# Token rows stored by partition and slot, gate and token kept as one record, and the third expert's loads held

### Which function is being tuned?

```python
# attention: q, k, v are (4, 8, 576, 64), w_phi is (64, 128)
def phi(x):
    proj = np.einsum('bhsd,df->bhsf', x, w_phi)
    proj = proj - np.max(np.abs(proj), axis=-1, keepdims=True)
    return np.concatenate([np.exp(proj), np.exp(-proj)], axis=-1)
q_p, k_p = (phi(q), phi(k))
kv = np.einsum('bhsf,bhsd->bhfd', k_p, v)
z = np.sum(k_p, axis=2)
x = num / den            # num = q_p @ kv, den = q_p . z + 1e-06
# experts: x is (2304, 512), w1 (8, 512, 1024), w2 (8, 1024, 512)
e_idx = np.argmax(logits, axis=1)
gate_w = probs[np.arange(N), e_idx]
for e in range(E):
    mask = e_idx == e
    h = np.maximum(x[mask] @ w1[e], 0.0)
    out[mask] = gate_w[mask, None] * eom[mask, e, None] * (h @ w2[e])
# feed-forward: w_in (512, 2048), w_out (2048, 512)
h = x @ w_in
return (h * (1.0 / (1.0 + np.exp(-h)))) @ w_out
```

### Which lines change?

Tokens lie in `x_rows` by half, partition and slot, so a group is stored with one DMA, and `tok_b` numbers these places instead of tokens. Gate and token number lie side by side in `rec`, are stored with one DMA into `rec_rows` and gathered together into `rec_t`; the token number in the last column of `y` comes from there. SyncE waits for two y stores before it loads the third expert's chunks. On GpSimd `low_hidden(0)` moves ahead of the second gather, the gathers of the first two records move ahead of the fifth gather of rows, and the first also ahead of `low_hidden(1)`. In `second_tile_up` the last eight products go by half first and chunk second.

```diff
@@ -54,7 +54,7 @@
     NF, NS, NQ = FF // (2 * P), N // (2 * P), 4
     STEPS = SB * NF
     GRANULES = NS * NQ
-    assert N == SB * 2 * HALF_T and NF == 8 and D == 4 * P
+    assert SLOTS == 9 and N == SB * 2 * HALF_T and NF == 8 and D == 4 * P
 
 
 
@@ -78,8 +78,8 @@
     BY_POOL = 3
     assert KD * FE == KF * D == CH // 2 * CW
 
-    x_tok = nc.dram_tensor("x_tok", (N, D), F32, kind="Internal").ap()
-    gate_tok = nc.dram_tensor("gate_tok", (N, 1), F32, kind="Internal").ap()
+    x_rows = nc.dram_tensor("x_rows", (N, D), F32, kind="Internal").ap()
+    rec_rows = nc.dram_tensor("rec_rows", (N, 2), F32, kind="Internal").ap()
     y_sorted = nc.dram_tensor("y_sorted", (NPAD, YROW), F32, kind="Internal").ap()
     h2_rows = nc.dram_tensor("h2_rows", (NS * NQ * P, 4 * 2 * P), F32, kind="Internal").ap()
 
@@ -96,12 +96,11 @@
 
 
         ident = alloc(ctx, "ident", [P, P])
-        gate_t = alloc(ctx, "gate_t", [P, T_MAX])
+        rec_t = alloc(ctx, "rec_t", [P, 2 * T_MAX])
         tab_e = alloc(ctx, "tab_e", [P, T_MAX], I32)
         tab_o = alloc(ctx, "tab_o", [P, T_MAX], I32)
         tab_c = alloc(ctx, "tab_c", [P, E], I32)
         idx = alloc(ctx, "idx", [P, T_MAX], I32)
-        idx_f = alloc(ctx, "idx_f", [P, T_MAX])
 
         ids_f = alloc(ctx, "ids_f", [P, N // P])
         ids = alloc(ctx, "ids", [P, N // P], I32)
@@ -264,6 +263,7 @@
         at_order = kept[:, 128:192].rearrange("p (i e) -> p i e", e=E)
         hot_sum = kept[:, 192:196].bitcast(BF16)
         first_tok = kept[:, 196:205].bitcast(BF16).rearrange("p (a s) -> p a s", a=2)
+        rec = kept[:, 208:208 + 2 * TS].rearrange("p (s a) -> p s a", a=2)
         first_idx, expert_at = ids[:, 0:1], ids[:, E:2 * E]
         tok_at = qT[:].rearrange("p s c t -> p (s c t)").bitcast(BF16)[:, 0:TS * 2 * T_MAX].rearrange("p (a t s) -> p a t s", s=TS, a=2)
 
@@ -409,13 +409,8 @@
             def store_x(g):
                 sp.wait_ge(x_done, 2 * (g + 1))
                 cols = slice(g % H * DH, (g % H + 1) * DH)
-                for b in range(2):
-                    first = (2 * (g // H) + b) * S
-                    at = (QS + 1) * b
-                    sp.dma_start(x_tok[first:first + QS * P, cols].rearrange("(p j) d -> p j d", j=QS),
-                                 xg[g % 2][:, at:at + QS, :]).then_inc(x_stored[g % 2], 16)
-                    sp.dma_start(x_tok[first + QS * P:first + S, cols],
-                                 xg[g % 2][64 * b:64 * (b + 1), QS, :]).then_inc(x_stored[g % 2], 16)
+                rows = x_rows[g // H * (N // 2):(g // H + 1) * (N // 2), cols].rearrange("(p s) d -> p s d", s=SLOTS)
+                sp.dma_start(rows, xg[g % 2][:, :, :]).then_inc(x_stored[g % 2], 16)
 
             def load_group(g, par, qk_there=False):
                 if not qk_there:
@@ -487,18 +482,12 @@
             for g in range(GROUPS - 2, GROUPS):
                 store_x(g)
             sp.wait_ge(gate_ready, 1)
-            gate = per_tok[5][:].rearrange("p (c s) -> p c s", s=SLOTS)
-            gate_rows = gate_tok.rearrange("(c b s) a -> b c (s a)", c=2, b=2)
-            with nc.allow_non_contiguous_dma(reason="one number of a token"):
-                for b in range(2):
-                    sp.dma_start(gate_rows[b, :, 0:QS * P].rearrange("c (p j) -> p c j", j=QS),
-                                 gate[:, :, (QS + 1) * b:(QS + 1) * b + QS]).then_inc(gate_stored, 16)
-                    sp.dma_start(gate_rows[b, :, QS * P:S].rearrange("c p -> p c"),
-                                 gate[64 * b:64 * (b + 1), :, QS]).then_inc(gate_stored, 16)
-
+            sp.dma_start(rec_rows.rearrange("(h p s) a -> p h (s a)", h=2, s=SLOTS),
+                         rec.rearrange("p (h s) a -> p h (s a)", h=2)).then_inc(gate_stored, 16)
             sp.wait_ge(tile_loaded[1], 16)
             for c in range(2, CH):
                 to_ahead(1, c, expert_chunk(second_expert, c))
+            sp.wait_ge(y_stored, 2 * 16)
             with sp.Fori(2, E) as e:
                 expert = sp.value_load(expert_at[0:1, ds(e, 1)], min_val=0, max_val=E - 1)
                 for c in range(CH):
@@ -651,19 +640,22 @@
                 nc.gpsimd.iota(tile_no[:], [[1, T_MAX], [0, TS]], base=0, channel_multiplier=0,
                                allow_small_or_imprecise_dtypes=True)
 
-            def number(half, slots, base, pattern, cm):
-                step(nc.gpsimd.iota(tok_b[64 * half:64 * (half + 1), 0, slots], [[0, pattern[0][1]]], base=base, channel_multiplier=0,
-                                    allow_small_or_imprecise_dtypes=True))
-                step(nc.gpsimd.iota(tok_b[64 * half:64 * (half + 1), 1, slots], pattern, base=0, channel_multiplier=cm,
-                                    allow_small_or_imprecise_dtypes=True))
+            def number_places():
+
+                step(nc.gpsimd.iota(tok_b[:, 0, :].rearrange("p (h s) -> p h s", h=2), [[8 * P, 2], [0, SLOTS]], base=8,
+                                    channel_multiplier=8, allow_small_or_imprecise_dtypes=True))
+                step(nc.gpsimd.iota(tok_b[:, 1, :].rearrange("p (h s) -> p h s", h=2), [[P, 2], [1, SLOTS]], base=-8,
+                                    channel_multiplier=1, allow_small_or_imprecise_dtypes=True))
 
             def number_tokens(bp):
+
                 for b in range(2):
                     at = SLOTS * bp + (QS + 1) * b
                     first = (2 * bp + b) * S
-                    for half in range(2):
-                        number(half, slice(at, at + QS), first + half * 64 * QS, [[1, QS]], QS)
-                    number(b, slice(SLOTS * bp + QS, SLOTS * bp + QS + 1), first + QS * P, [[0, 1]], 1)
+                    step(nc.gpsimd.iota(rec[:, at:at + QS, 1], [[1, QS]], base=first, channel_multiplier=QS,
+                                        allow_small_or_imprecise_dtypes=True))
+                    step(nc.gpsimd.iota(rec[64 * b:64 * (b + 1), SLOTS * bp + QS:SLOTS * bp + QS + 1, 1], [[0, 1]], base=first + QS * P,
+                                        channel_multiplier=1, allow_small_or_imprecise_dtypes=True))
 
             def split_first(c):
 
@@ -704,9 +696,9 @@
             def first_gather():
                 pool.wait_ge(first_idx_ready, 1)
                 for x_st in x_stored:
-                    pool.wait_ge(x_st, 4 * 16 * (H // 2))
+                    pool.wait_ge(x_st, 16 * (H // 2))
                 nc.gpsimd.indirect_dma_start(
-                    out=first_x[:, :], out_offset=None, in_=x_tok[0:N // 2, :],
+                    out=first_x[:, :], out_offset=None, in_=x_rows[0:N // 2, :],
                     in_offset=bass.IndirectOffsetOnAxis(ap=first_idx, axis=0)).then_inc(tile_loaded[0], 16)
 
             def beside_small_steps(g):
@@ -733,9 +725,10 @@
                 elif g == 5:
                     number_tiles()
                 elif g == 6:
-                    number_tokens(0)
+                    number_places()
                 elif g == 7:
-                    number_tokens(1)
+                    for half in range(2):
+                        number_tokens(half)
                 if g == H + 4:
                     first_gather()
                 if g < GROUPS - 1:
@@ -746,14 +739,14 @@
                 if t >= 3:
                     pool.wait_ge(tileT_done, t - 1)
                 nc.gpsimd.indirect_dma_start(
-                    out=xt[t % 2][:, :], out_offset=None, in_=x_tok[:, :],
+                    out=xt[t % 2][:, :], out_offset=None, in_=x_rows[:, :],
                     in_offset=bass.IndirectOffsetOnAxis(ap=idx[:, t:t + 1], axis=0)).then_inc(tile_loaded[t % 2], 16)
 
             def gather_gate(t):
                 if t >= 2:
                     pool.wait_ge(y_moved, t - 1)
                 nc.gpsimd.indirect_dma_start(
-                    out=gate_t[:, t:t + 1], out_offset=None, in_=gate_tok[:, :],
+                    out=rec_t[:, 2 * t:2 * t + 2], out_offset=None, in_=rec_rows[:, :],
                     in_offset=bass.IndirectOffsetOnAxis(ap=idx[:, t:t + 1], axis=0)).then_inc(gate_loaded[t % 2], 16)
 
             def low_rows(t):
@@ -770,17 +763,17 @@
 
             pool.wait_ge(idx_ready, 1)
             for x_st in x_stored:
-                pool.wait_ge(x_st, 4 * 16 * (GROUPS // 2))
+                pool.wait_ge(x_st, 16 * (GROUPS // 2))
             gather(1)
+            low_hidden(0)
             gather(2)
-            low_hidden(0)
             gather(3)
             low_rows(2)
+            pool.wait_ge(gate_stored, 16)
+            gather_gate(0)
+            low_hidden(1)
+            gather_gate(1)
             gather(4)
-            low_hidden(1)
-            pool.wait_ge(gate_stored, 4 * 16)
-            gather_gate(0)
-            gather_gate(1)
             for t in range(1, T_MAX):
                 if t > 1:
                     low_hidden(t)
@@ -1098,8 +1091,8 @@
                     for half in range(2):
```

(18 more changed lines are left out.)

### Where does the old version spend its time?

How to read it: one execution, slowest core, us unless ns; L and a number is a source line. 1 busy time by engine, 2 the same in 40 slices (tenths; PEclk the granted TensorE clock), 3 DMA queues, 4 the chain that set the end, 5 groups by cost and what they waited for, 6 DMA issues and landing times.

```text
span 881.0 us, 19934 instructions
## 1 busy us (share of the span) xinstructions
PE 859.6 (98%) x7258; PEld 776.0 (88%) x7259; DVE 574.0 (65%) x864; ACT 429.7 (49%) x789; POOL 307.4 (35%) x275
## 2 busy tenths in 40 slices
PE   7999999999799999999999999999999999999996
PEld 6888888887688888888888899999999999999996
DVE  4777788787436999616008456632668997888872
ACT  4666665643243334433344567754766634334330
POOL 5575646825455676545554310000000011111110
PEclk9999999999999999999999999999999999999999
DMA  4344446637815777611611057655377644434420
GB/s 114 100 113 107 108 115 199 185 90 129 302 60 185 233 260 250 214 48 41 185 36 60 14 137 187 177 142 140 104 210 198 180 156 141 123 122 141 124 81 36
DMA packets 128322, 122.22 MB, mean 139 GB/s; under 512 B 36672, under 2 KB 103360, under 8 KB 128256
## 3 DMA queue, kind: packets, MB, share of 16 engines
q1 hardware_dynamic: 119920, 103.16, 41.3%
q0 software_dynamic: 4304, 11.30, 4.2%
q10 hardware_dynamic: 4032, 6.86, 2.1%
HBM read 86.40 MB, written 34.89 MB: 138 GB/s over the span
## 4 chain that ended last, share of the span: by engine, by line
PE 90%; SPq 2%; DMA 2%; POOL 2%; issue 1%; DVE 1%; ACT 1%; ACTq 0%; POOLq 0%; DVEq 0%
PE bank L821 23%; PE bank L823 23%; PE bank L822 23%; PE bank L898 4%; PE bank L837 3%; PE bank L851 3%; PE bank L1145 2%; PE bank L816 2%; PE bank L878 1%; PE bank L1046 1%; PE bank L1184 1%; PE bank L871 1%; DMA y_sorted<-y 1%; PE bank L860 1%; DMA gate_t<-gate_tok,idx 1%
## 5 line engine op out<-in xcount | busy, mean ns | idle before, releaser
L804 POOL DMA_INDIRECT out<-temps,ids x18 | 25.1, 1395 | 323.5 <-DVE temps L1964 321.0
L821 PE MATMUL bank<-ops,place 128*128 128x384 f32 (+1 forms) x357 | 119.1, 334 | 0.0
L823 PE MATMUL bank<-ops,place 128*128 128x384 f32 (+1 forms) x357 | 118.3, 331 | 0.0
L822 PE MATMUL bank<-ops,place 128*128 128x384 f32 (+1 forms) x357 | 118.3, 331 | 0.0
L768 POOL TENSOR_TENSOR h_lo<-h_raw,h_hi 128x512 fp32r<-128x512 f32 x48 | 75.2, 1588 | 117.2 <-ACT h_hi L1406 117.2
L1934 DVE CAST w_hi<-ahead 128x1024 fp32r<-128x1024 f32 x56 | 54.0, 965 | 72.8 <-PE bank L823 67.7
L2026 DVE TENSOR_TENSOR temps<-temps,bank 128x384 f32<-128x384 f32 x72 | 39.6, 553 | 74.0 <-PE bank L823 74.0
L1936 DVE TENSOR_TENSOR w_lo<-ahead,w_hi 128x1024 fp32r<-128x1024 f32 x56 | 86.6, 1546 | 1.9
L821 PE MATMUL bank<-place,ops 128*128 128x256 f32 x294 | 83.2, 283 | 0.0
L822 PE MATMUL bank<-place,ops 128*128 128x256 f32 x294 | 83.2, 283 | 0.0
L823 PE MATMUL bank<-place,ops 128*128 128x256 f32 x294 | 83.2, 283 | 0.0
(11 more groups left out here) (275 smaller groups left out, 2215.6 us busy)
## 6 DMA issues: line engine op xcount, KB each, us to landing
ahead<-in_moe_w SPq DMA_DIRECT2D x64, 512.0 KB, 4.6
h_rows<-temps SPq DMA_DIRECT2D x96, 192.0 KB, 2.6
w_raw<-h_rows SPq DMA_DIRECT2D x17, 512.0 KB, 3.8
y_sorted<-y ACTq DMA_DIRECT2D x25, 256.5 KB, 3.3
raw<-h_rows SPq DMA_DIRECT2D x10, 512.0 KB, 3.7
tail<-h_rows SPq DMA_DIRECT2D x9, 512.0 KB, 3.6
qk<-in_k SPq DMA_DIRECT2D x16, 256.0 KB, 2.9
vs<-in_v SPq DMA_DIRECT2D x16, 256.0 KB, 2.9
```

What stands on the lines that cost most here:

```text
L804: nc.gpsimd.indirect_dma_start(out=out[:, :], out_offset=bass.IndirectOffsetOnAxis(ap=ids[:, t:t + 1], axis=0), in_=o_sb[2 * (s % 2) + i], ...
L821: mm(o, left_hi, right_hi, start=first, stop=False, skip_group_check=shared)
L822: mm(o, left_hi, right_lo, start=False, stop=False, skip_group_check=shared)
L823: return mm(o, left_lo, right_hi, start=False, stop=last, skip_group_check=shared)
```

### How fast was the old version?

| | before |
|---|---|
| time, median of 3 runs | 881.28 us (880.9 to 882.95) |
| the profiled execution's own time | 882.75 us |
| its span | 881.0 us |
| TensorE matmul busy | 859.6 us (98%) |
| VectorE busy | 574.0 us (65%) |
| ScalarE busy | 429.7 us (49%) |
| GpSimd busy | 307.4 us (35%) |
| chain that ended last, share of PE | 90% |
| the same, share of SPq | 2% |

### What was expected?

TensorE was taken to bound the kernel, with work for 98% of the span, so only its standstills pay. 881.3 less 6.4 for the expert-stage stall and 0.3 for reordering gave 874.6 us, range 872.8 to 877.4.

### Did it help?

New time over old: 0.9896, so faster.

The changed kernel takes 871.99 us (median of 4 runs, 871.39 to 872.58) against 881.32 us before (880.9 to 882.95): a ratio of 0.9896, 95% interval 0.9877 to 0.9915. That is 9.3 us less, 2.6 us more than forecast. The profiled execution took 872.43 us with a span of 870.5 us; before it was 882.75 and 881.0, so the two traces differ by 10.5 us, a little more than the medians.

The account below looks back on a forecast made before the run.

Parts of the forecast that it names:

- The main cause of the gain: Start of the expert stage: TensorE waits for xt_lo and h_lo behind late gates and a 7.00 us store; 6.4 us.
- the smaller gate store: Ahead of the expert stage: gates stored as 256 pieces instead of 2304, helping the gather land near 216; no separate size.
- the stall: Start of the expert stage: 1.8 us waiting for xt_lo, 3.4 for h_lo, 1.2 from the lower clock; together 6.4 us.
- the reordered steps: Expert stage: the reordered second tile and the earlier low_hidden(0) give perhaps 0.3 us.
- The two waits: Start of the expert stage: TensorE waits 1.8 us for xt_lo and 3.4 us for h_lo, both on one chain.
- the clock: After the expert-stage gap: granted clock 0.90 for 12 us, costing about 1.2 us more.
- the attention term: Attention stage: three fewer store issues a group on SyncE, plus GpSimd's shorter numbering, give 0 to 0.5 us.
- GpSimd's new order: Start of the expert stage: first gate gather goes out 3 us earlier or more, ahead of tile 1's h_lo, landing near 216.
- Tile 0's store: Start of the expert stage: lands by 223 to 226 us against 230.5, leaving under 1 us of waiting for h_lo.
- The slower end that was feared: Expert stage: tile 2's gather lands late behind low_hidden(0), TensorE stands some 3 us, time 884.5 us; slower given 0.03.

### Why was the prediction wrong where it was, and right where it was?

**The main cause of the gain held, and runs show it.** The prediction said that the loss sits at the start of the expert stage: the first gates come late, the first y store takes 7.00 us because the third expert's 4 MB of weights run beside it, ScalarE waits for it in order, and TensorE runs dry. The stretch from the last attention products to the end of tile 2 fell from 57.29 to 49.78 us, 7.5 of the 10.5 us between the two traces. The largest part that one edit gives is the hold (SyncE waits for two y stores before it loads those weights). Added alone to the kernel before, it took the median from 881.68 to 877.08 us, the stretch from 57.29 to 54.55 us and the store from 7.0 to 2.9 us. Taken alone out of the changed kernel, it cost 2.6 us, the stretch grew to 53.95 us and the store took 6.9 us again.

**The other half comes with gates that arrive earlier.** With the hold in both and GpSimd's old order in both, the old layout, gates and product order need 54.55 us for the stretch and the new ones 49.95 us. In the first the DMA engines moved 50 GB/s from 200 to 212 us, behind a gate store of small pieces, and the gate gather that followed took 6.02 us among the second expert's late weight chunks; in the second they moved 299 GB/s, and ScalarE had the gates 2.7 us sooner although their gather was issued no earlier. The prediction had this part too, as the smaller gate store. That it is the gate store and not something else in the new layout is argued from these rows; no run changed it alone at its real size.

**The stall's size was forecast too small.** The prediction put the stall at 1.8 + 3.4 + 1.2 = 6.4 us and some 0.3 us for the reordered steps; the stretch gave 7.5 us. The reordered products gave at most 0.1 us by themselves (the first matmul behind the second tile's transposes starts 26.13 us into the stretch before, 26.00 us after). The two waits were read right, but the clock was counted only from 236 us on. The granted clock had fallen before, as the 0.96 of the 12 us up to there says: the first matmul behind the gap, at 235.48 us, was followed by the next after 0.79 us and the five behind it by 0.43 us each, where the pace is 0.23 us. That adds an estimated 0.3 us. And a row of waits counts idle time from the modelled end of the last matmul (0.39 us long), while matmuls here follow each other every 0.23 us. So the start of the next one moves by some 0.2 us more than the row says. Landmarks that both traces share measure such a gap better than the sum of waits. The Trainium skill, Perfetto Trace Analysis, in its summary of the profiler window per engine type, says that TensorE's reported end is an estimate; the 0.39 us beside the pace of 0.23 fits that.

**The step that failed is the attention term.** The prediction said "TensorE lost only 0.2 us there to a late q load" and counted 0 to 0.5 us for three fewer store issues a group. Between the traces of before and after, the attention stretch from 121 us on shrank by 2.2 us. With each group stored by four DMAs again, the same stretch was 2.1 us longer in one trace and 0.3 us in another, and the median 1.6 us higher on one chip (872.67 against 871.11, ranges that overlap); with eight it was 879.28 us, 8.2 us higher, and TensorE waited 8.1 us for q loads. So the issues do cost time, and their number is the cause; what the step from four to one is worth is known only as 0 to some 2 us. With 1.6 us left in, the changed kernel would take 873.6 us, inside the range. The rest of the miss is the 0.8 us by which the stall was put too small and 0.7 us in the later tiles.

Two signs stood in the trace of before (chain, start, length, what):

```profile
129.05 0.56 SPq L415
...
148.39 0.48 SPq L397
148.91 3.80 DMA qk<-in_q
...
168.58 1.24 issue
```

The chain had some 20 us of SyncE's queue in one piece, from 129.05 to 148.9 us, which says that the queue had no slack left. And TensorE had a gap of 1.24 us at 168.58, in the middle of a run of matmuls, put down to "issue"; it is the largest wait of TensorE between 120 and 188 us, and the forecast does not mention it. The late q load and a short gap before it make up 0.8 us of the 2.2 (the block of 48 projections behind it begins 33.51 us into the stretch instead of 32.68); nearly all of the rest is the gap at 168.58. That gap came at the same matmul in all three traces where it appeared, all with four stores a group (0.95 to 1.24 us). It is in none of the five undisturbed traces with one store, nor in the fourth with four, nor in the one with eight. So it does not simply grow with the number of stores.

**What lies in that gap was argued and not shown.** In the three traces with it the instruction loader's packet (queue q8) landed at 165 to 168 us and none between 160 and 165; in the five traces with one store a group, and in the four-store trace without the gap, a packet landed between 160 and 164. The DMA engines were 0.90 to 1.12 busy from 164 to 168 us with the gap, 0.60 to 0.84 without. That fits code that came late behind data. The Trainium skill, Runtime: NRT & Kernel Launch, section Instruction fetch mechanics, says that a sequencer fetches its next page through a DMA queue of its own while it executes the current one. These packets agree with it; no run delayed such a packet by itself.

**GpSimd's new order worked as drawn and was worth nothing.** The prediction had the first gates land near 216 us, and tile 0 was scaled at 216.22 without waiting for them. But with GpSimd's old order of gathers and low parts the changed kernel took 871.29 us, so the record is early enough without the new one. The order matters only when the weights are not held: then it is worth 1.0 us (875.66 against 874.62).

**The gate store was miscounted.** The forecast said 2304 pieces before the change; it was 768, as four numbers in a row went as one piece. The direction held: 2304 real pieces took 14.28 us to land and made the stretch 7.4 us longer. The Trainium skill, DMA: Bandwidth & Descriptors, section Specifications, gives 512 B as the smallest transfer at line rate; the engines 0.93 busy at 48 GB/s from 208 to 212 us, against 1.03 busy at 371 GB/s after the change, agree.

**Tile 0's store was put at 223 to 226 us and landed before 220.7.** Nothing hung on it, as TensorE wanted h_lo only later. The slower end that was feared, the second gather late behind low_hidden(0), did not occur: TensorE has no wait for it.

**0.7 us were not foreseen and stay unexplained.** A tile of the steady expert stage takes 12.31 us instead of 12.34, over 20 tiles. All nine traces that build on the changed kernel have 12.31, with the hold or without, in either order and with any number of x stores; the kernel before has 12.34 with the hold too. So it comes with what these share: the layout, the record, or the new order of the second tile's products.

### What carries over to other kernels?

- Loads that nobody needs for a long time should be tied to the end of the small transfers that somebody waits for. One semaphore wait ahead of weights that TensorE never waits for, in the changed kernel either, gave 4.6 us here by the medians, 2.7 us of it visible in the stretch where it acts.
- Read a queue's slack from the chain that ended last, and not from TensorE's table of waits: where some 20 us of one queue's issues stand in a row, issues taken from it can count, even if the wait seen in that execution is 0.2 us. How much has to be taken from several executions, as the loss varied from 0.3 to 2.2 us here. A gap that a trace can't name is a cost until a second trace of the same kernel lacks it.
- Before pricing many small pieces, take the count from the bytes and sizes of the issue table, and price a stall by landmarks that both traces have.

### What did the runs show of the hardware that was not expected?

- A store of 2304 pieces of four bytes in two DMAs took 14.28 us to land from its issue, and a q load issued behind the same kind of store took 10.84 us, where the median is 2.9 us; a store of 256 pieces of 72 bytes landed in 3.5 us.
- The same y store of 256.5 KB took 5.5 to 7.0 us beside the weight loads and at most 2.9 us without them.
- In three traces TensorE stood still for 0.95 to 1.24 us at the same matmul, with the DMA engines 0.90 to 1.12 busy from 164 to 168 us and no semaphore to wait for.
